# Two 64-row products side by side in the feed-forward layers

### What is the reference?

```python
def _moe_ref(x, w_gate, w_val, w_out):          # 320 -> 1536 -> 320
    gate = 1.0 / (1.0 + np.exp(-(x @ w_gate)))
    val = x @ w_val
    return (gate * val @ w_out).astype(np.float32)

def _moe2_ref(x, w1, w2, w3, w_out):            # 320 -> 768 -> 320
    h = np.maximum(np.maximum(x @ w1, x @ w2), x @ w3)
    return (h @ w_out).astype(np.float32)
```

### What does the change do?

The eighth matmul of a sum takes rows 0 to 63 alone (weights' low part times x's high part of the last 64 features). In the gated layer the eighth ones of the gate and value sums, in the max layer those of the second and third sums, are taken out of the sums and issued one behind the other: one on partitions 0 to 63, the other on 64 to 127, each into its own bank, all 128 columns wide. The latter reads `again`, a copy of x's high part on partitions 64 to 127, since x_hi holds the low rest there. The first sum of the max layer keeps its own, of 64 rows. The product of low weights with x's low rest, which the full matmul included, is gone. In the max layer the completion of the second and third sum is told together. `fold` is gone, and its values go by way of x2.

```diff
-def layer_inputs(nc, eng, raw_ready, raw, hi, lo, split_done, base):
+def layer_inputs(nc, eng, raw_ready, raw, hi, lo, again, split_done, base):
     raw_ready()
     nc.vector.tensor_copy(hi, raw).then_inc(split_done, 1)
+    nc.vector.tensor_copy(again[64:128, :], raw[64:128, 2, :])
...
-def products(nc, out, w_hi, w_lo, x_hi, x_lo, cols):
+def products(nc, out, w_hi, w_lo, x_hi, x_lo, cols, shared=False):
...
-    seq += [(w_hi[:, 2, cols], x_hi[:, 2, :]), (w_lo[:, 2, cols], x_hi[:, 2, :])]
+    seq += [(w_hi[:, 2, cols], x_hi[:, 2, :])] + ([] if shared else [(w_lo[0:64, 2, cols], x_hi[0:64, 2, :])])
     for n, (w, x) in enumerate(seq):
-        last = mm(out, w, x, start=n == 0, stop=n == len(seq) - 1)
+        last = mm(out, w, x, start=n == 0, stop=not shared and n == len(seq) - 1)
     return last
+
+
+def low_rest(nc, out_a, w_a, out_b, w_b, x_hi, again, cols):
+    nc.tensor.matmul(out_a, w_a[0:64, 2, cols], x_hi[0:64, 2, :], start=False, stop=True)
+    return nc.tensor.matmul(out_b, w_b[64:128, 2, cols], again[64:128, :], start=False, stop=True)
...
-                products(nc, p_gate[m % 2][:, :], g_hi, g_lo, x_hi[:, b], x_lo[:, b], cols)
+                products(nc, p_gate[m % 2][:, :], g_hi, g_lo, x_hi[:, b], x_lo[:, b], cols, shared=True)
                 pe.wait_ge(hid_done, since(i * M1 + (m - 1)))
-                products(nc, p_val[m % 2][:, :], v_hi, v_lo, x_hi[:, b], x_lo[:, b], cols).then_inc(gv_done, 1)
+                products(nc, p_val[m % 2][:, :], v_hi, v_lo, x_hi[:, b], x_lo[:, b], cols, shared=True)
+                low_rest(nc, p_gate[m % 2][:, :], g_lo, p_val[m % 2][:, :], v_lo, x_hi[:, b], again[:, b],
+                         cols).then_inc(gv_done, 1)
...
-                    products(nc, bank_of(b, m, n)[:, :], w_hi[:, n], w_lo[:, n], x_hi[:, b], x_lo[:, b], cols).then_inc(p_done, 1)
+                    last = products(nc, bank_of(b, m, n)[:, :], w_hi[:, n], w_lo[:, n], x_hi[:, b], x_lo[:, b], cols,
+                                    shared=n > 0)
+                    if n == 0:
+                        last.then_inc(p_done, 1)
+                low_rest(nc, bank_of(b, m, 1)[:, :], w_lo[:, 1], bank_of(b, m, 2)[:, :], w_lo[:, 2], x_hi[:, b],
+                         again[:, b], cols).then_inc(p_done, 2)
```

More of the change, by code:

```diff
@@ L855, in gated_layer @@
         x_lo = sb("x_lo", [128, 2, 2, TOK], F32R)
+        again = sb("again", [128, 2, TOK], F32R)
         gate = sb("gate", [128, 2, TOK])
@@ L859, in gated_layer @@
         h_lo = sb("h_lo", [128, 2, TOK], F32R)
-        fold = sb("fold", [128, TOK])
         bank = [ctx.enter_context(nc.psum_tensor(f"gbank{n}", [128, 512], F32)) for n in range(7)]
@@ L969, in keep_out @@
                 for at in (0, 64):
-                    nc.scalar.activation(fold[at:at + 64, :], p_out[2][64 - at:128 - at, :],
+                    nc.scalar.activation(x2[at:at + 64, i, 2, :], p_out[2][64 - at:128 - at, :],
                                          ACT.Copy).then_inc(fold_done, 1)
@@ L1002, in ready @@
                         dve.wait_ge(gv_done, since(i * M1 - M1))
-                layer_inputs(nc, dve, ready, inputs.x_raw[b], x_hi[:, b], x_lo[:, b], split, i * 3)
+                layer_inputs(nc, dve, ready, inputs.x_raw[b], x_hi[:, b], x_lo[:, b], again[:, b], split, i * 3)
             def weights_lo(k):
@@ L1023, in keep_out @@
                 dve.wait_ge(fold_done, i * 3 + 2)
-                nc.vector.tensor_tensor(x2[:, i, 2, :], p_out[2][:, :], fold[:, :], op=ALU.add).then_inc(x2_done, 1)
+                nc.vector.tensor_tensor(x2[:, i, 2, :], p_out[2][:, :], x2[:, i, 2, :], op=ALU.add).then_inc(x2_done, 1)
             def run_block(i, b, split_next):
@@ L1075, in max_layer @@
         x_lo = sb("x_lo2", [128, 2, 2, TOK], F32R)
+        again = sb("again2", [128, 2, TOK], F32R)
         hid = sb("hid2", [128, 3, 2, TOK])
@@ L1209, in ready @@
                         dve.wait_ge(p_done, since((i - 1) * (3 * M2)))
-                layer_inputs(nc, dve, ready, x2[:, i], x_hi[:, b], x_lo[:, b], split, i * 3)
+                layer_inputs(nc, dve, ready, x2[:, i], x_hi[:, b], x_lo[:, b], again[:, b], split, i * 3)
             def weights_lo(m):
```

### What did one profiled run look like?

One profiled execution on the slowest core, in us unless ns is written; L12 is line 12 of the kernel. 1 busy time (PEld: TensorE's weight loads), 2 busy tenths in 40 slices (PEclk: granted clock), 3 DMA queues, 4 the chain that ended last, 5 costly groups with the idle time before them and its releaser, 6 DMA issues. The chain is left out here.

```text
span 1122.5 us, 25047 instructions
## 1 busy us (share of the span) xinstructions
PE 1025.4 (91%) x10832; PEld 887.4 (79%) x10832; DVE 489.1 (44%) x652; ACT 349.1 (31%) x636; POOL 231.1 (21%) x375
## 2 busy tenths in 40 slices
PE   3454999999999997899999999999997999999997
PEld 2354888898899896788888888888885888888886
DVE  6664587675473223552324223332225542333432
ACT  1232455554355432433222222222223211111111
POOL 0194849485764600000000000000000000000000
PEclk9565599998599979899999999999998999999999
DMA  4370154554242215730000200000002100000000
GB/s 138 92 214 18 48 152 136 137 139 120 69 113 82 84 45 125 187 96 1 29 1 20 63 1 1 0 0 0 0 0 65 44 24 24 1 24 12 12 23 23
DMA packets 46382, 66.31 MB, mean 59 GB/s; under 512 B 19308, under 2 KB 36204, under 8 KB 45036
## 3 DMA queue, kind: packets, MB, share of 16 engines
q1 hardware_dynamic: 46284, 64.87, 20.8%
HBM read 56.99 MB, written 7.86 MB: 58 GB/s over the span
## 5 line engine op out<-in xcount | busy, mean ns | idle before, releaser
L322 POOL TENSOR_TENSOR inv_step<-inv 128x30 f32<-128x30 f32 (+9 forms) x180 | 117.8, 655 | 140.0 <-DVE inv L579 126.4
L1032 DVE TENSOR_TENSOR hid<-gate,gbank 128x512 f32<-128x512 f32 x72 | 49.5, 687 | 203.6 <-ACT gate L978 203.6
L763 PE MATMUL mbank<-x_hi,w_hi 128*128 128x512 f32 x324 | 127.5, 393 | 6.7 <-DVE w_lo L1217 6.7
L763 PE MATMUL mbank<-x_hi,w_lo 128*128 128x512 f32 x324 | 126.9, 392 | 0.0
L330 POOL TENSOR_TENSOR inv<-inv,inv_step 128x30 f32<-128x30 f32 (+9 forms) x180 | 111.4, 619 | 14.1
L978 ACT ACTIVATE gate<-gbank 128x512 f32<-128x512 f32 x72 | 43.1, 598 | 225.9 <-PE gbank L763 225.9
L442 PE MATMUL bank<-a_m,lent_w 104*128 104x128 f32 x384 | 66.2, 343 | 38.6 <-ACT a_m L630 19.1
L442 PEld LDWEIGHTS bank<-a_m,lent_w 104*128 104x128 f32 x384 | 60.9, 249 | 41.2 <-issue 35.1
L763 PE MATMUL gbank<-x_hi,g_hi 128*128 128x512 f32 x216 | 84.9, 393 | 9.0 <-DVE v_lo L1012 9.0
L1234 DVE TENSOR_TENSOR hid<-hid,mbank 128x512 f32<-128x512 f32 x72 | 49.4, 687 | 96.9 <-PE mbank L763 93.5
L763 PE MATMUL mbank<-x_lo,w_hi 128*128 128x512 f32 x216 | 85.2, 394 | 0.0
(11 more groups left out here) (117 smaller groups left out, 1931.4 us busy)
## 6 DMA issues: line engine op xcount, KB each, us to landing
lent_w<-kb_in SPq DMA_DIRECT2D x12, 832.0 KB
vu_rows<-v_in SPq DMA_DIRECT2D x12, 832.0 KB, 6.9
r_m<-r_in SPq DMA_DIRECT2D x24, 416.0 KB
lent_x<-w_in SPq DMA_DIRECT2D x12, 429.8 KB
a_t<-a_in SPq DMA_DIRECT2D x12, 416.0 KB
x<-y_t SPq DMA_DIRECT2D x96, 40.0 KB
out<-o_sb SPq DMA_DIRECT2D x6, 640.0 KB, 3.2
lent_w<-moe_w SPq DMA_DIRECT2D x18, 128.0 KB, 2.3
```

The lines of the kernel that those rows point to most:

```text
L322: product = nc.gpsimd.tensor_tensor(part, column, row, op=ALU.mult)
L763: last = mm(out, w, x, start=n == 0, stop=n == len(seq) - 1)
L1032: nc.vector.tensor_tensor(hid[:, m % 2, :], gate[:, m % 2, :], p_val[m % 2][:, :], op=ALU.mult).then_inc(hid_done, 1)
```

### How fast was the old version?

| | |
|---|---|
| median of 3 runs | 1119.9 us (1116.28 to 1127.23) |
| the profiled execution's own time | 1124.26 us |
| its span | 1122.5 us |
| TensorE matmul (PE) busy | 1025.4 us, 91%, 10832 instructions |
| TensorE weight load (PEld) busy | 887.4 us, 79% |
| VectorE (DVE) busy | 489.1 us, 44% |
| ScalarE (ACT) busy | 349.1 us, 31% |

### Faster or slower?

The kernel now needs 3.2% more time.

| | before | after |
|---|---|---|
| median | 1123.37 us (1116.28 to 1127.23, 4 runs) | 1158.61 us (1152.58 to 1164.61, 4 runs) |
| span of the profiled execution | 1122.5 us | 1155.2 us |
| PE busy, instructions | 1025.4 us, x10832 | 1058.1 us, x10832 |
| from the gated layer's first product to the end of the span | 669.7 us | 705.0 us |

The ratio is 1.0321, with a 95% interval of 1.0239 to 1.0403: 3.2% slower, where a gain of 1% was forecast. The last line leaves out the recurrence, whose length differs from run to run: it is the span less the first start, 1122.5 - 452.8 and 1155.2 - 450.2. The layers take 35.3 us more, as much as the medians differ. Each figure of that line comes from one profiled execution.

A forecast was written before the change was run, and what follows sets the result against it. TensorE was taken to bound the kernel from 450 us to the end. Pairs removing 24.5 us, crossings giving back 11 us and small terms of 1.7 us made -12 to -13 us: 1107 us, range 1094 to 1124.

The forecast's parts named there:

- That TensorE alone bounds the layers, without a gap: From 450 us to the end TensorE bounds the kernel; a matmul taken away is worth 0.227 us.
- That two 64-row matmuls on opposite halves, all 128 columns wide, share one place: In both layers, a pair takes about one place instead of two: 108 x 0.227 = 24.5 us removed.
- the price of the crossings: Whole array to halves and back, per pair: 0.02 to 0.10 us a crossing, 0.10 for two; 11 us goes back.
- two crossings in the recurrence: Read in the recurrence: 40 rows to 128, about 0.14 us where 0.03 is usual; 104 to 40, almost nothing lost.
- The slower case that the prediction named: Halves run one after the other, crossings cost 0.10 us each: 22 us lost, about 1143 us; slower by over 1%: 0.15.
- The small terms: VectorE copy before each layer's first block, 1 us in all; one more 0.69 us maximum at the max layer's end.

### Why was the prediction wrong?

The main cause of the outcome: a 64-row matmul between whole ones (of 128 rows) makes TensorE's array change from whole to halves and back. Each such trip costs 0.40 us, nearly as much as two whole matmuls, which start 0.227 us apart. The change makes 144 trips, 108 with a pair and 36 with a lone narrow matmul, and each pair saves one place of 0.227 us: 144 x 0.40 - 108 x 0.227 = 33 us, and the layers became 35.3 us longer.

- That TensorE alone bounds the layers, without a gap, held: it stayed busy for all of 900 to 1000 us, and its matmul starts there fell from 501 to 465.
- That two 64-row matmuls on opposite halves, all 128 columns wide, share one place held. It was inferred and then seen: both start at 701.43 us, and with both on the same half the layers took 27.1 us more, 0.25 us a pair.
- The step that failed first is the price of the crossings: "I take 0.02 to 0.10 us a crossing, 0.10 for the two of a pair". The two of a pair cost 0.41 us, so 108 x 0.31 = 33 us were missing. The estimate came from two crossings in the recurrence, one from 40-row to 128-row matmuls (weights 40 columns wide on both sides) and one from 104 rows to 40. It read one distance each time, from the last start before the crossing to the first after it. The price lies in three distances (0.32, 0.43 and 0.34 us where 0.227 is usual), and part of it goes with the width of the narrow product: with 32 columns in the lone one a trip cost 0.34 us, with 128 columns 0.39.
- Both crossings were also misread. The trace of the kernel before has these rows:

```profile
436.63 0.22 PE L462 MATMUL bank<-r_m,s_rows 40*40 40x64 f32 x1
436.83 0.26 PE L468 MATMUL bank<-gr_m,kb_rows 128*40 128x64 f32 x2
```
```profile
440.97 0.28 PE L451 MATMUL bank<-r_m,vu_t 104*128 104x128 f32 x1
441.17 0.25 PE L462 MATMUL bank<-r_m,s_rows 40*40 40x64 f32 x1
```

  The first distance is 0.20 us, not the 0.14 that was read, where 0.03 is usual; at 17 of the 22 crossings of this kind it is 0.15. The second, where "almost nothing" was said to be lost, is 0.20 us where 0.11 is usual. That makes 0.17 + 0.09 = 0.26 us for the two (0.21 with the commoner 0.15), and 108 x 0.26 = 28 us would have eaten the 24.5 us of the pairs: the rows at hand, read right, forecast no gain.
- The step that was left out: the lone narrow product of the max layer's first sum. The prediction counted 108 pairs and gave that product no term, though the change cuts it to 64 rows as well. It makes 36 more trips and has no partner to win a place with. Made whole again, it gave back 14.4 us of the layers' time; cut to 64 rows in the kernel before, with nothing else changed, it cost 15.5 us.
- Together: 1107 + 33 + 14.5 = 1155 us; measured 1158.6. The forecast started from 1119.9 us, and with a fourth run the median of the kernel before is 1123.4, which is the other 3.5. The forecast's own terms (-24.5 + 11 + 1.7) add up to -11.8, so to 1108 us and not 1107.
- The slower case that the prediction named, halves one after the other at 1143 us, rested on a wrong mechanism. The halves ran together and the kernel was slower still.
- The small terms (the copy before each layer's first block and the later release at the end, put at 1.7 us) were small. TensorE's waits for other engines in the two layers grew from 17.2 us (9.0 + 6.7 + 1.0 + 0.5) to 18.5 us (9.4 + 7.2 + 1.1 + 0.8). The new order with all products whole took 1127.93 us, a ratio of 1.0029 to the kernel before, with 1 inside its interval (0.9987 to 1.0072).
- Not the number of rows as such costs: with 96 rows in place of 64 the kernel took 1124.18 us, a ratio of 0.9993.

The Trainium skill bears on this: "TensorEngine Tiling (Array Packing)", Key Properties, says that changing the tiling mode drains the engine while a change of tile within a mode does not. The traces agree: it is 0.32 us from the last whole start to the first narrow one where 0.227 is usual, and a second narrow matmul in the same trip adds an ordinary place (1.31 us against 1.09 from the last whole start to the second whole one behind the trip, with the pair on one half and on two).

With two pairs to a trip the starts part the price. The distances are 0.32, 0.34, 0.32 and 0.34 us (700.37, 700.69, 701.03, 701.35, 701.69). Each of the two that end at a change between whole and halves is 0.09 us over a place, and each of the two that follow a matmul whose weights were not loaded ahead is 0.11 over: 2 x 0.09 + 2 x 0.11 = 0.40 us. That the 0.11 is the load that nothing hides fits the trace, where such a matmul is recorded as 0.50 us long instead of 0.39; that the 0.09 is a wait until the array has run empty is argued and was never varied alone.

### What carries over to other kernels?

Price a change of the array from whole to halves by the trip, there and back, and by weights as wide as your own: 0.40 us here for 512 columns of fp32r at full clock and weights 128 columns wide. Each pair side by side wins 0.227 us, so one pair to a trip loses 0.18 us, two break even (1124.26 us against 1124.22 for the same order whole), and more than two were not run. Do not cut a lone matmul between whole ones to 64 rows to save work: it takes its full place and adds a trip (15.5 us for 36 of them here), while 96 rows cost what 128 do within what the runs can tell. And read a price from several starts in a row, before and behind the change, not from one distance.

### What did the runs show that was not expected?

- The price does not end with the trip. The next eight distances between whole matmuls add up to 1.84 us with two pairs to a trip (701.69 to 703.53) and to 1.82 for the same matmuls in the same order with all products whole (701.82 to 703.64), so 0.02 us more. In the gated layer of the changed kernel, 72 x 0.02 = 1.4 us is about what is missing between the 13 us of its trips and the 14.3 us by which it grew. Why the pace takes so long to come back is open.
- PE busy cannot tell a good matmul from a dear one: it stood at 100% of the stretch both before and after, while the starts in 100 us fell by 7%. PEld busy did fall, from 86.78 to 76.19 us in the same 100 us, with 465 loads started there instead of 500 and the two of a pair running at the same time.
